# Attention from host-laid-out q and k, masks by a scan, and two sets of banks

## The edit

The host lays out q and k as columns (head dimension on the partitions, as the matmul wants them; 512 KB per unit) and k and v as rows (512 KB per unit), so k is loaded in both forms. The transposes of q and k and their copies are gone. The columns are loaded from SyncE's queue, the rows from ScalarE's. The decay mask and the powers for q come from a scan on VectorE. Decayed q is formed on GpSimd from the columns. Scores, results and increments have banks of their own for each of the two batch entries. The first two units have no part from the state. The weights w_in and the gate weights are laid out contiguously too.

```diff
-        qkv = take("qkv", [P, U * B, 3, DM])
-        qT = take("qT", [P, 2, PAIRS, C])
-        kT = take("kT", [P, 2, PAIRS, C])
+        qk_t = take("qk_t", [P, U * B, 2, PAIRS, C])
+        kv_n = take("kv_n", [P, U * B, 2, DM])
...
-
-            sp.wait_ge(zrow_ok, 1)
-            sp.dma_start(skew_dram.ap(), zrow[0:SK, :, :].rearrange("p h w -> p (h w)")).then_inc(skew_out, 16)
-            load(0, 1, 0)
-            load(0, 1, 1)
-            sp.wait_ge(skew_out, 16)
-            for g in range(P // SK):
-                skewed = bass.AP(tensor=skew_dram, offset=C - 1 - g * SK, ap=[[H * TW - 1, SK], [TW, H], [1, C]])
-                sp.dma_start(dmask[g * SK:(g + 1) * SK, :, :], skewed).then_inc(mask_in, 16)
...
-            sp.dma_start(wg[:, :, E:2 * E], w_ogate.rearrange("(j p) e -> p j e", p=P),
-                         allow_slow_non_contiguous=True).then_inc(wg_in, 16)
-
+            def load_qk(n):
+                sp.dma_start(qk_t[:, n % (U * B)], qk_cols[n]).then_inc(qk_in[n % (U * B)], 16)
+
+            def reload_qk(n):
+
+                sp.wait_ge(qk_ok, n - U * B + 1)
+                if n - U * B >= B:
+                    sp.wait_ge(qdec_ok, n - U * B - B + 1)
+                load_qk(n)
+
+            sp.dma_start(lam_sb[:, :], lam).then_inc(lam_in, 16)
+            for n in range(U * B):
+                load_qk(n)
+            sp.dma_start(wg[:, :, :], w_gates).then_inc(wg_in, 16)
             sp.wait_ge(consts_ok, 1)
             sp.dma_start(rows_dram[N:N + 1, :], zero_row[0:1, :]).then_inc(init_out, 16)
-            with sp.Fori(1, NC // U) as i:
-                for sl in range(U * B):
-
-                    sp.wait_ge(state_mm, U * B * (i - 1) + sl + 1)
-                    load_unit(i, sl)
+            for n in range(U * B, NT):
+                reload_qk(n)
 
             def load_in(kt):
...
+                sp.dma_start(raw_in[:, kt % 2, :, :], w_in[kt]).then_inc(raw_in_in[kt % 2], 16)
...
             def decay(i, first, last):
                 for sl in range(U * B):
-                    if last and sl >= B:
-                        continue
                     n = U * B * i + sl
                     b = sl % B
-                    pool.wait_ge(k_in[sl], 16 * (i + 1))
-                    if not (first and sl < B):
-                        pool.wait_ge(state_mm, n - 1)
-                    else:
-                        pool.wait_ge(mask_in, 16 * (P // SK))
-                        pool.wait_ge(tables_ok, 1)
-                    nc.gpsimd.tensor_tensor(kdec[:, b, :, :], qkv[:, sl, 1, :].rearrange("p (h d) -> p h d", h=H),
-                                            dmask[:, :, C - 1].unsqueeze(2).broadcast_to([P, H, D]),
-                                            ALU.mult).then_inc(kdec_ok, 1)
-                    if not (first and sl < B):
-                        pool.wait_ge(kv_ok, n - 1)
-                    nc.gpsimd.tensor_tensor(kvdec[:, b, :, :], kv[:, b, :, :],
-                                            lpow_c[:, :].unsqueeze(2).broadcast_to([P, PAIRS, P]),
-                                            ALU.mult).then_inc(kvdec_ok, 1)
+                    past = not (first and sl < B)
+                    future = not (last and sl >= B)
+                    if past:
+
+                        pool.wait_ge(qk_in[sl], 16 * (i + 1))
+                        if not (first and sl < 2 * B):
+                            pool.wait_ge(inter_ok, n - 2 * B + 1)
+                        if first and sl == B:
+                            pool.wait_ge(qpow_ok, 1)
+                        nc.gpsimd.tensor_tensor(qdecT[:, b], qk_t[:, sl, 0], qpow[:, :, :], ALU.mult).then_inc(qdec_ok, 1)
+                    if future:
+                        pool.wait_ge(kv_in[sl], 16 * (i + 1))
+                        if past:
+                            pool.wait_ge(state_mm, n - B + 1)
+                        elif sl == 0:
+                            pool.wait_ge(mask_ok, 1)
+                        nc.gpsimd.tensor_tensor(kdec[:, b, :, :], kv_n[:, sl, 0, :].rearrange("p (h d) -> p h d", h=H),
+                                                dmask[:, :, C - 1].unsqueeze(2).broadcast_to([P, H, D]),
+                                                ALU.mult).then_inc(kdec_ok, 1)
+                    if past and future:
+                        pool.wait_ge(kv_ok, n - B + 1)
+                        nc.gpsimd.tensor_tensor(kvdec[:, b, :, :], kv[:, b, :, :],
+                                                qpow[:, :, C - 1].unsqueeze(2).broadcast_to([P, PAIRS, P]),
+                                                ALU.mult).then_inc(kvdec_ok, 1)
...
+            def load_kv(n):
+                act.dma_start(kv_n[:, n % (U * B)], kv_rows[n]).then_inc(kv_in[n % (U * B)], 16)
+
+            def attend(i, last):
                 for sl in range(U * B):
                     n = U * B * i + sl
-                    b = sl % B
                     if last and sl == U * B - 1:
                         before_last()
-                    if not (last and sl == U * B - 1):
-
-                        act.wait_ge(k_tr, n + 2)
-                        if not (first and sl == 0):
-                            act.wait_ge(qk_ok, n)
-                        nc.scalar.copy(kT[:, 1 - b], heads(1)).then_inc(kT_ok, 1)
                     act.wait_ge(av_ok, n + 1)
-                    nc.scalar.copy(x[:, i, 0, :, sl * P:(sl + 1) * P], heads(4)).then_inc(xhi_ok, 1)
-
...
+                    nc.scalar.copy(x[:, i, 0, :, sl * P:(sl + 1) * P], heads(4 + 2 * (sl % B))).then_inc(xhi_ok, 1)
+                    again = n + U * B - 1
+                    if U * B <= again < NT:
+                        act.wait_ge(state_mm, n)
+                        load_kv(again)
+
+            for n in range(U * B):
+                load_kv(n)
+            for i in range(NC // U - 1):
+                attend(i, False)
...
+            def flat(a):
+                return a[:, :, :].rearrange("p h c -> p (h c)")
+
+            dve.wait_ge(ident_ok, 1)
+            nc.vector.tensor_copy(mask_one[:, :, :], ident[:, :].unsqueeze(1).broadcast_to([P, H, C]))
+            dve.wait_ge(after_ok, 1)
             dve.wait_ge(lam_in, 16)
...
-            for r in range(2):
-                mine = lpow[r * D:(r + 1) * D, :, :].rearrange("p (g r) c -> p r g c", r=2)[:, r]
-                nc.vector.tensor_copy(lpow_c[r * D:(r + 1) * D, :], mine[:, :, C])
-                last = nc.vector.tensor_copy(qpow[r * D:(r + 1) * D, :, :], mine[:, :, 1:C + 1])
-            last.then_inc(tables_ok, 1)
-            dve.wait_ge(tables_ok, 1)
-
-            def q_part(n, b, free):
-
-                dve.wait_ge(q_tr, n + 1)
-                if free:
-                    dve.wait_ge(qk_ok, n - 1)
-                nc.vector.tensor_copy(qT[:, b], heads(0)).then_inc(qT_ok, 1)
-                if free:
-                    dve.wait_ge(inter_ok, n - 1)
-                nc.vector.tensor_tensor(qdecT[:, b], heads(0), qpow[:, :, :], ALU.mult).then_inc(qdec_ok, 1)
+            link(nc.vector.tensor_tensor(mask_mul[:, :, :], after[:, :].unsqueeze(1).broadcast_to([P, H, C]),
+                                         lam_sb[:, 0:H].unsqueeze(2).broadcast_to([P, H, C]), ALU.mult))
+
+            nc.vector.tensor_tensor_scan(flat(dmask), flat(mask_mul), flat(mask_one), 0.0, ALU.mult, ALU.add).then_inc(mask_ok, 1)
+
+            def decay_powers():
+                pair_lam = lam_sb[:, H:H + PAIRS].unsqueeze(2)
+                dve.wait_ge(pow_zero, 1)
+                nc.vector.tensor_copy(pow_mul[:, :, 1:C], pair_lam.broadcast_to([P, PAIRS, C - 1]))
+                link(nc.vector.tensor_copy(pow_one[:, :, 0:1], pair_lam))
+                nc.vector.tensor_tensor_scan(flat(qpow), flat(pow_mul), flat(pow_one), 0.0, ALU.mult, ALU.add).then_inc(qpow_ok, 1)
 
             def mask_part(n, b, free):
                 dve.wait_ge(qk_ok, n + 1)
                 if free:
                     dve.wait_ge(av_ok, n - 1)
                 for r in range(2):
-                    last = nc.vector.tensor_tensor(sc[:, b, r], heads(2 + r),
+                    last = nc.vector.tensor_tensor(sc[:, b, r], heads(2 * b + r),
                                                    dmask[:, :, :].rearrange("p (g r) c -> p r g c", r=2)[:, r],
                                                    ALU.mult)
                 last.then_inc(masked, 1)
...
-                    if not end:
-                        q_part(n + 1, 1 - b, not (first and sl == 0))
+                    else:
+                        mask_part(n + 1, 1 - b, not (first and sl == 0))
+                    if first and sl == 0:
+                        decay_powers()
+                    xcols = slice(sl * P, (sl + 1) * P)
                     dve.wait_ge(xhi_ok, n + 1)
-                    nc.vector.tensor_tensor(x[:, i, 1, :, sl * P:(sl + 1) * P], heads(4),
-                                            x[:, i, 0, :, sl * P:(sl + 1) * P].bitcast(F32),
```

(210 more changed lines are left out.)

## The program it belongs to

```python
for b in range(nb):                      # blocks of positions
    intra = einsum('bhic,bhjc->bhij', qb, kb) * Dmask      # Dmask = lam^(i-j), i >= j
    intra = einsum('bhij,bhjd->bhid', intra, vb)
    inter = einsum('bhid,bhde->bhie', qb * lam_pow, kv_state)
    out[:, :, sl] = intra + inter
    kv_state = lam_block * kv_state + einsum('bhsd,bhse->bhde', kb * rev_pow, vb)
x = out as 1536 tokens x 512
h = maximum(x @ w_in, 0); x = (h * h) @ w_out
# then each token goes to the expert with its largest logit
```

## The kernel as it stood

| what | value |
|---|---|
| time, median of 3 runs | 576.0 us (575.77 to 577.55) |
| time of the profiled execution | 577.63 us |
| its span in the profile | 575.9 us |
| TensorE (PE) busy | 548.3 us, 95% |
| VectorE (DVE) busy | 287.8 us, 50% |
| ScalarE (ACT) busy | 203.6 us, 35% |
| GpSimd (POOL) busy | 69.8 us, 12% |
| DMA packets | 68237, of them 41231 under 512 B |
| DMA moved | 63.31 MB, mean 110 GB/s |
| chain that ended last | 90% PE, 4% DVE, 2% DMA |

### Its profile

The page is one execution under the profiler, slowest core; times in us unless marked ns, Lnnn a source line. Parts: engine busy times, 40 slices in busy tenths (PEclk is TensorE's granted clock), DMA queues, the critical chain, the costliest instruction groups (busy, mean ns, idle before and its releaser), DMA issues.

```text
span 575.9 us, 9208 instructions
## 1 busy us (share of the span) xinstructions
PE 548.3 (95%) x2971; PEld 455.3 (79%) x2972; DVE 287.8 (50%) x449; ACT 203.6 (35%) x314; POOL 69.8 (12%) x76
## 2 busy tenths in 40 slices
PE   6899999999999999999999994899999999999994
PEld 5788888888888887888887883688888888778883
DVE  4777764445333232233331248775628485995221
ACT  1122353444332222222222246445226456771220
POOL 2543000000000000000000001321213221222100
PEclk8899999999999999999999997799999999999998
DMA  8977443233020000041002112893716483961000
GB/s 164 196 157 151 106 129 109 76 109 92 18 74 1 0 1 1 1 166 52 0 0 95 50 47 102 272 317 149 255 37 219 183 281 134 323 248 36 18 25 2
DMA packets 68237, 63.31 MB, mean 110 GB/s; under 512 B 41231, under 2 KB 50447, under 8 KB 68178
## 3 DMA queue, kind: packets, MB, share of 16 engines
q1 hardware_dynamic: 65570, 55.36, 32.5%
q0 software_dynamic: 2640, 7.61, 3.6%
HBM read 56.40 MB, written 7.60 MB: 111 GB/s over the span
## 4 chain that ended last, share of the span: by engine, by line
PE 90%; DVE 4%; DMA 2%; issue 1%; ACT 1%; ACTq 0%; SPq 0%; POOL 0%; DVEq 0%; POOLq 0%
PE bank L975 23%; PE bank L1054 23%; PE bank L1191 15%; PE bank L1178 13%; PE bank L938 6%; PE bank L1010 2%; PE bank L960 2%; PE bank L1019 2%; PE bank L999 2%; DVE wexp L889 1%; PE bank L1064 1%; DMA dmask<-decay_rows 1%; ACT wexp L508 1%; DMA lam_sb<-in_lam 0%; DMA decay_rows<-zrow 0%
## 5 line engine op out<-in xcount | busy, mean ns | idle before, releaser
L975 PE MATMUL bank<-x,win 128*128 (+1 forms) x576 | 139.1, 392 | 0.0
L1054 PE MATMUL bank<-wout,hsplit 128*128 128x512 f32 x576 | 137.4, 389 | 0.0
L1054 PEld LDWEIGHTS bank<-wout,hsplit 128*128 128x128 f32 x576 | 108.1, 188 | 22.5
L975 PEld LDWEIGHTS bank<-x,win 128*128 128x128 f32 x576 | 107.2, 188 | 22.5 <-issue 0.2
L1191 PE MATMUL bank<-wexp,h2T 128*128 x384 | 96.0, 399 | 2.9 <-DVE h2T L894 2.9
L1178 PE MATMUL bank<-wexp,xsT 128*128 x384 | 94.2, 394 | 0.4 <-DVE xsT L894 0.4
L1191 PEld LDWEIGHTS bank<-wexp,h2T 128*128 128x128 f32 x384 | 70.0, 188 | 16.4 <-issue 3.6
L1178 PEld LDWEIGHTS bank<-wexp,xsT 128*128 128x128 f32 x384 | 70.8, 188 | 14.6 <-issue 0.6
L743 DVE TENSOR_TENSOR hsplit<-sq_h,hsplit 128x512 fp32r<-128x512 f32 x48 | 33.3, 693 | 83.2 <-ACT hsplit L525 83.1
L738 DVE TENSOR_TENSOR sq_h<-bank,relu_h 128x512 f32<-128x512 f32 x48 | 33.2, 691 | 79.7 <-ACT relu_h L516 79.7
L889 DVE TENSOR_TENSOR wexp<-raw_e,wexp 128x1024 f32 x56 | 65.1, 1218 | 6.6 <-ACT wexp L508 6.6
(11 more groups left out here) (147 smaller groups left out, 421.1 us busy)
## 6 DMA issues: line engine op xcount, KB each, us to landing
raw_e<-in_moe_w SPq DMA_DIRECT2D x64, 512.0 KB, 4.8
raw_in<-in_moe_w_in SPq DMA_DIRECT2D x16, 256.0 KB, 3.1
raw_out<-in_moe_w_out SPq DMA_DIRECT2D x16, 256.0 KB, 2.7
qkv<-in_q SPq DMA_DIRECT2D x12, 256.0 KB, 3.3
qkv<-in_k SPq DMA_DIRECT2D x12, 256.0 KB, 4.4
qkv<-in_v SPq DMA_DIRECT2D x12, 256.0 KB, 4.6
x_rows<-y_sb SPq DMA_DIRECT2D x12, 256.0 KB, 2.2
dmask<-decay_rows SPq DMA_DIRECT2D x4, 128.0 KB, 3.5
```

Source lines behind the costliest of these rows:

```text
L975: last = nc.tensor.matmul(bank[kt % 2][:, :], win[:, a, j, kt * P:(kt + 1) * P], x[:, blk, c, j, :], start=(j == 0 and (a, c) == THREE[0]) ...
L1054: last = nc.tensor.matmul(bank[4 + r][:, :], hsplit[:, kt % 2, a, r * P:(r + 1) * P], wout[:, c, kt, :], start=(kt == 0 and (a, c) == THRE ...
```

## On the chip

Run time went down by 2.2%.

| | before | after |
|---|---|---|
| time, median of 4 executions | 575.9 us (575.5 to 577.6) | 563.5 us (562.8 to 563.6) |
| ratio after / before | | 0.9777 (95% interval 0.9756 to 0.9797) |
| profiled execution, time | 577.63 us | 562.81 us |
| profiled execution, span | 575.9 us | 561.1 us |
| first masked product starts | 16.31 us | 11.63 us |

The account below looks back on a forecast made before the run. TensorE was taken to stay the limit of steady attention units, with the MLP part untouched. Savings of 10 + 1.8 + 6 + 0.7, less about 1 us, gave 576.0 - 17.5 = 558.5 us, range 555 to 564 us.

Parts of the forecast that it names:

- A steady unit stays bound by TensorE and loses 1.02 us: Steady attention units: without 8 transposes of q and k, 5.12 us becomes about 4.1 us; ten units save about 10 us.
- The first two units save 1.8 us for the missing state part: Start of attention: the two first units have no part from the state, which saves about 1.8 us more.
- The first masked product starts at 9 to 10 us, 6 us saved, less 1 us for late loads: Start of attention: without DRAM for the mask, 6 to 7 us earlier than 16.31 us; late loads cost about 1 us.
- The granted clock dips while TensorE waits: Start of attention: the granted clock probably dips again while TensorE waits for data, as before; no size given.
- The end of the stage saves 0.7 us: End of attention: own bank removes about 1.5 us wait, but MLP's first matmuls wait for split weights; net about 0.7 us.
- The rival, that DMA would carry only 166 GB/s: Attention loads: at 166 GB/s, a unit takes 6.3 us and the kernel 582 us; held unlikely, slower given 0.03.
- The sum of 17.5 us: Whole kernel: 10 + 1.8 + 6 + 0.7, less about 1 us for late loads, taken from 576.0 us.

## Afterwards

### Why the prediction was right in direction and promised 5 us too much

The main cause of the measured gain is that TensorE, which limits a steady unit, no longer transposes q and k. With the transposes alone put back the changed kernel took 571.7 instead of 563.1 us, 8.6 us of the 12.9 us that separated it from the kernel before on that chip, and a unit took 5.17 instead of 4.29 us. The second cause is the start: the first masked product comes 4.7 us earlier, because no mask is read back from DRAM, no transposes stand ahead of it and its loads are issued earlier. With the mask's way through DRAM alone put back the changed kernel took 570.9 us, 7.8 us more. The two add up to more than 12.9 us, since in the kernel before the transposes of the first units ran while the mask was still on its way, and since the larger loads now slow the mask's way itself (its store took 5.59 us instead of 2.77 us). How the 4.7 us divide between mask, transposes and loads was not tried.

Forecast were 558.5 us, in a range of 555 to 564 us; 563.5 us is just inside it. Step by step:

- **A steady unit stays bound by TensorE and loses 1.02 us.** The bound was right: TensorE has no gap from 20 to 50 us. The size was off, and this is the largest step that failed. A unit went from 5.12 to 4.29 us, 0.83 us, and putting the transposes back added 0.88 us. The forecast took the block's length in the chain of waits as its price. The part from the state, which followed the transposes, was shown with 0.89 us before and with 1.09 us after, so the chain had put part of its time down to the transposes. Ten units were to save 10 us; at the measured 0.83 us they save 8.3 us.
- **The first two units save 1.8 us for the missing state part.** Of this only one part could appear here: the state part of unit 0 ended at 14.56 us, ahead of the first masked product at 16.31 us, and so was already inside the saving at the start. The first interval, which held that of unit 1, shrank by 2.5 us. A unit at full rate without a state part takes 3.20 us (14.87 to 18.07 us in the changed kernel), 1.09 us less than one with it; 0.83 us are the transposes; the rest, about 0.5 us, is fewer slow matmuls. The state part alone was not tried. With the step above that makes 10.0 us where 11.8 us were forecast.
- **The first masked product starts at 9 to 10 us, 6 us saved, less 1 us for late loads.** The position was missed: it started at 11.6 us. The scan was ready in time, at 7.7 us. The columns of unit 0 landed at 7.0 us and those of unit 1 at 9.51 us, because 4 MB of loads, issued within 3.5 us on two queues, shared 422 GB/s, and by 9.5 us 1.51 MB of rows, most of them not needed yet, had come on the other queue. The scores of unit 1 then took 2.08 us instead of the 1.09 us of full rate. With the later loads held back the first masked product started at 9.87 us and the kernel took 560.4 us, 2.7 us less. The sum was hardly hurt, as the forecast had set 1 us aside for late loads: 5 us were counted and 4.7 us came.
- **The granted clock dips while TensorE waits.** The matmuls did run at half rate until 14.0 us (417 to 421 ns each instead of 272 to 275 ns). Such matmuls stood in the kernel before too (two blocks of 1.76 and 2.01 us after its first masked product), so little of it enters the difference.
- **The end of the stage saves 0.7 us.** Measured 0.6 us: 3.1 instead of 3.7 us from the last but one masked product to the MLP. The wait ahead of the last unit is gone and 0.97 us stand ahead of the MLP; the chain names no releaser for them, but VectorE was then splitting the weights (56.89 to 58.17 us).
- **The rival, that DMA would carry only 166 GB/s, did not come about.** The stage carries 260 to 269 GB/s in its steady part, where TensorE never waits, and 422 GB/s at the start.
- **Profile against median.** The sum of 17.5 us was built on positions in a profile whose execution took 577.6 us, and was taken from a median of 576.0 us. Attention gained 15.2 us between the two profiles, the two profiled executions differ by 14.8 us and the medians by 12.4 us. So of the miss of 5 us about 2.3 us lie in the steps above, 0.4 us behind attention, and 2.4 us in comparing an execution at the long end of its spread with one at the short end.

By the Trainium skill's page "DMA: Bandwidth & Descriptors", section "Queues, rings and completion order", each DMA engine takes turns, packet by packet, between the queues it has work for. The trace agrees in the totals: from 3 to 9.5 us the two full queues moved 1.23 and 1.51 MB. The runs do not show the order of single packets.

### What to carry to other kernels

Where an engine is the limit and has no gap, price what is taken off it by the difference of two periods, or by a run, not by the length of its block in a chain of pipelined matmuls: here 1.02 us was shown and 0.83 us came back. Where a kernel starts on its loads and fills two queues, the first operands on one queue share the rate with whatever the other carries, needed or not; here holding back what was not needed yet until the first two operands had landed gave 2.7 us for two waits. And before a saving is read off a profile, look at where that one execution lies among the times of its kernel.

### What the runs showed of the hardware

**A running sum costs nearly twice a product.** On the timeline of the changed kernel (start us, us, engine, line, operation, count) the product of two 128x1024 tiles and the scan over as many elements stand one after the other, with a small GpSimd operation beside the scan:

```profile
4.17 1.24 DVE L619 TENSOR_TENSOR mask_mul<-after,lam_sb 128x1024 f32<-128x1024 f32 x1 [1.89 <-DMA lam_sb<-in_lam]
...
5.44 2.29 DVE L622 TENSOR_TENSOR_SCAN dmask<-mask_mul,mask_one 128x1024 f32<-128x1024 f32 x1
5.51 2.30 POOL L351 TENSOR_SCALAR_AFFINE_SELECT le_mat<-le_mat 1x64 f32<-1x64 f32 x1
```

The scan takes 2.29 us against 1.24 us. The Trainium skill's page "DVE: opcode table, instruction layouts, handler registers and perf-mode slots", section "Datapath and trigger behaviour", says that the scan runs at half throughput, and the trace roughly agrees.

**A select on GpSimd did not end before the scan.** The select on 1x64 elements took 2.30 us and ended 0.08 us after the scan; the same operation took 0.28 us in the kernel before. In the runs with the transposes put back, with the loads held back, and of the changed kernel once more, the select that met the scan was the one on 128x64 elements: it took 1.51 us and again ended 0.08 us after the scan, where without a scan (the mask through DRAM) it took 0.29 us. Memsets on GpSimd beside the scan kept their length (0.51 us for the 1x512 one). The Trainium skill's page "SBUF — State Buffer", section "SBUF: two separate sides", describes an exclusive lock between a VectorE instruction with two SBUF inputs and a GpSimd operation that reads SBUF, held for the whole instruction; these four traces agree with it. It cost nothing here, as GpSimd's first work for a unit was not waited for.

**Matmuls at half rate where the view shows a clock of 1.00.** From 7 to 14 us of the changed kernel single matmuls took 417 to 421 ns, and the first of a set up to 582 ns, against 272 to 275 ns for most of them later, while the windows give a granted clock of 1.00. The two do not contradict each other. The trace holds records of the granted clock only from some point on, and a window without a record shows 1.00. In each of four runs the first record says 1.00, the higher level (2.4 GHz), and the matmuls change from 421 to about 273 ns at that point: at 14.0 us in the changed kernel, at 16.1 us in its second profile, at 10.7 us with the transposes put back and at 11.1 us with the loads held back. The run with the transposes put back shows the change, with TensorE busy without a gap from 6.76 us:

```profile
8.66 2.08 PE L935 MATMUL bank<-qk_t 64*128 64x128 f32 x16
10.67 1.10 PE L931 MATMUL bank<-ident,qk_t 128*128 128x128 f32 x8
11.70 1.16 PE L935 MATMUL bank<-qk_t 64*128 64x128 f32 x16
```

So a shown 1.00 at a kernel's start is to be checked against the length of one matmul. In the two runs where the rate rose early TensorE had no gap between the first two sets of scores; in the two where it rose late it had one of 0.5 us. Whether the gap is the reason was not tried, and the same kernel rose at 14.0 us once and at 16.1 us once, so part of the 2.7 us from holding the loads back (0.5 us in the profiles) comes by way of the clock and may not be owed to the loads.

**Decayed q on GpSimd** took 1.27 us, where the two products with a broadcast operand took 1.06 us at the same size. Nothing waited for it, and the reason was not looked for.
